# Diagonal and first level of the decayed attention scores as one product, issued in one burst

**Profiler page.** One profiled execution on the slowest core, in us unless ns is written; L12 is line 12 of the kernel. 1 busy time (PEld: TensorE's weight loads), 2 busy tenths in 40 slices (PEclk: granted clock), 3 DMA queues, 4 the chain that ended last, 5 costly groups with the idle time before them and its releaser, 6 DMA issues.

```text
span 968.6 us, 26932 instructions
## 1 busy us (share of the span) xinstructions
PE 939.8 (97%) x11872; PEld 913.1 (94%) x11872; DVE 548.6 (57%) x915; ACT 455.1 (47%) x874; POOL 68.5 (7%) x81
## 2 busy tenths in 40 slices
PE   4689999999999999999999999999999999999998
PEld 3589999999999999999999999999999999999998
DVE  8878686686675866867844444344433433434333
ACT  2547636547456465465465753333333333333332
POOL 1261000000000000000001640000000000000000
PEclk9999999999999999999999999999999999999999
DMA  6453211211303112212006410000000000000000
GB/s 186 96 151 92 58 51 27 57 52 41 92 4 79 52 26 58 51 26 83 3 22 252 158 34 1 25 1 25 0 25 0 24 0 24 0 12 13 1 25 25
DMA packets 15795, 47.25 MB, mean 49 GB/s; under 512 B 2864, under 2 KB 6832, under 8 KB 15696
## 3 DMA queue, kind: packets, MB, share of 16 engines
q1 hardware_dynamic: 13680, 40.85, 14.8%
q0 software_dynamic: 1536, 4.50, 1.6%
q10 hardware_dynamic: 480, 0.40, 0.2%
HBM read 35.71 MB, written 8.85 MB: 46 GB/s over the span
## 4 chain that ended last, share of the span: by engine, by line
PE 92%; DVE 4%; issue 2%; DMA 1%; ACT 1%; SPq 0%; POOL 0%; DVEq 0%; POOLq 0%; ACTq 0%
PE psum L1296 41%; PE psum L1309 40%; PE psum L1064 4%; PE psum L1024 2%; PE psum L1142 1%; PE psum L1107 1%; PE psum L1178 1%; PE psum L1170 1%; DVE arena L683 1%; PE psum L1100 1%; DMA x_raw<-y 0%; DVE arena L716 0%; DMA arena<-r_channels_dram 0%; PE psum L1245 0%; DVE blocks L770 0%
## 5 line engine op out<-in xcount | busy, mean ns | idle before, releaser
L1296 PE MATMUL psum<-x_hi,w_split 128*128 128x384 f32 x1536 | 394.8, 338 | 1.4 <-issue 1.4
L1309 PE MATMUL psum<-g_hi,w_split 128*128 128x384 f32 x1536 | 391.0, 336 | 0.0
L1296 PEld LDWEIGHTS psum<-x_hi,w_split 128*128 128x128 f32 x1536 | 281.2, 189 | 1.5 <-issue 1.5
L1309 PEld LDWEIGHTS psum<-g_hi,w_split 128*128 128x128 f32 x1536 | 276.8, 188 | 0.0
L1296 PE MATMUL psum<-x_lo,w_split 128*128 128x384 f32 x768 | 264.8, 345 | 3.9 <-DVE x_lo L807 3.3
L1309 PE MATMUL psum<-g_lo,w_split 128*128 128x384 f32 x768 | 261.5, 340 | 0.0
L514 ACT ACTIVATE g_hi<-gate 128x384 fp32r<-128x384 f32 x256 | 134.5, 525 | 181.0 <-DVE gate L826 98.4
L831 DVE TENSOR_TENSOR g_lo<-gate,g_hi 128x384 fp32r<-128x384 f32 x256 | 143.6, 561 | 126.0 <-ACT g_hi L514 126.0
L824 DVE TENSOR_TENSOR gate<-expo,psum 128x384 f32<-128x384 f32 x128 | 70.9, 554 | 162.6 <-ACT expo L510 162.6
L1296 PEld LDWEIGHTS psum<-x_lo,w_split 128*128 128x128 f32 x768 | 144.5, 188 | 6.9 <-issue 5.0
L1309 PEld LDWEIGHTS psum<-g_lo,w_split 128*128 128x128 f32 x768 | 144.2, 188 | 2.4
(11 more groups left out here) (94 smaller groups left out, 450.9 us busy)
## 6 DMA issues: line engine op xcount, KB each, us to landing
v_sb<-v_tokens_dram SPq DMA_DIRECT2D x8, 576.0 KB, 3.9
arena<-w_channels_dram SPq DMA_DIRECT2D x14, 288.0 KB, 4.7
arena<-k_channels_dram SPq DMA_DIRECT2D x14, 288.0 KB, 4.7
arena<-r_channels_dram SPq DMA_DIRECT2D x14, 288.0 KB, 4.6
x_scratch<-x_sb SPq DMA_DIRECT2D x7, 576.0 KB, 3.9
arena<-x_scratch SPq DMA_DIRECT2D x1, 4032.0 KB, 13.8
staging<-weights_dram SPq DMA_DIRECT2D x9, 384.0 KB, 3.8
blocks<-weights_dram SPq DMA_DIRECT2D x9, 384.0 KB, 3.1
```

What stands on the lines that cost most here:

```text
L1296: mm = pe.matmul(hidden(f), w_tile(f, lo, m * P), xx, start=n == 0, stop=n == 3 * KT - 1)
L1309: mm = pe.matmul(acc(to, m), w_tile(f, lo, (KT + m) * P), gg, start=f == 0 and n == 0, stop=f == NF - 1 and n == 2)
```

**Starting point.**

| what | value |
|---|---|
| median of 3 runs | 970.16 us (970.12 to 971.32) |
| the profiled execution | 970.43 us, span 968.6 us |
| TensorE busy | 939.8 us, 97% of the span |
| VectorE, ScalarE, GpSimd busy | 548.6, 455.1, 68.5 us |
| the chain that ended last | TensorE 92%, VectorE 4%; L1024 2%, L1064 4% |
| `down` or `up` with no burst ahead of it | 1.56 to 1.59 us on TensorE |
| ScalarE, 128x384 copy; 128x128 copy | 0.53; 0.26 us |
| ScalarE's wait right after the y copies, step 2 | 0.38 us, for L1296 |
| first near burst, level h = 1 of pair 0 | 0.68 us, from 8.54 us on |

**Task.**

```python
# r, k, v, w: (4, 8, 768, 48); u: (8, 48); then two MLPs of 384 -> 2048 -> 384 on 3072 tokens
for t in range(S):
    kt, vt, rt, wt = (k[:, :, t], v[:, :, t], r[:, :, t], w[:, :, t])
    cur = np.einsum('bhd,bhe->bhde', u[None] * kt, vt)
    y[:, :, t] = np.einsum('bhd,bhde->bhe', rt, state + cur)
    state = wt[:, :, :, None] * state + np.einsum('bhd,bhe->bhde', kt, vt)
...
x = np.ascontiguousarray(attn_out.transpose(0, 2, 1, 3)).reshape(B * S, H * D)
h = x @ w_in
g = np.where(h > 0.0, h, alpha * (np.exp(np.minimum(h, 0.0)) - 1.0))
x = g @ w_out                      # first MLP
h = x @ w_in
g = h * (1.0 / (1.0 + np.exp(-1.702 * h)))
return (g @ w_out)                 # second MLP, with its own weights
```

**Patch.** Before, the diagonal takes 48 matmuls of 32 keys by 64 columns (two heads of 32 queries) on `uk` and `r`, and level 1 takes 48 more of 32 columns on `kk` and `r`. After, both are one set of 48 matmuls of 64 columns: the keys operand `near_k` is k at even tokens and u times k at odd ones; the queries are, for odd columns, r itself, and for even columns the copy `near_r`, u times r at the even tokens in storage order (the pairs of slots are interleaved with a stride of two). The mask of the diagonal pick becomes "same pair of tokens, s <= t", and the pick of level 1 is gone. ScalarE makes six copies for `near_k` and four for `near_r` in place of four for `uk`; those for `near_r` stand after the copies of y. Both pairs of heads are done in one burst behind `down(14)`. The tile `staging` for weights is gone; its two places are in the arena, and the order of the first weight loads follows from that.

```diff
-N_UK, N_LEV, N_UPD, N_PICK, N_TREE = U, 12, 12, 7, 6
+N_UK, N_LEV, N_UPD, N_PICK, N_TREE = 10, 12, 12, 6, 6
...
+        near_k = [arena[:, q * UT:(q + 1) * UT].rearrange("p (u t two) -> p u t two", u=2, two=2)[:, :, :, 0] for q in Q_AT]
+        near_r = arena[:, UT:5 * UT].rearrange("p (a two u t) -> p a two u t", a=2, two=2, u=U)
...
-        w1_raw = [expo_flat, gate_flat, staging[:, 0:WF], staging[:, WF:2 * WF], x2_flat[:, 0:WF], spare[:, :]]
+        bonus = [arena[:, Q_AT[1] * UT + z * WF:Q_AT[1] * UT + (z + 1) * WF] for z in range(2)]
+        w1_raw = [expo_flat, gate_flat, *bonus, x2_flat[:, 0:WF], spare[:, :]]
...
-                    act.activation(uk[:, u, :], kk[:, u, :], ACT.Copy, scale=ucol[:, u:u + 1]).then_inc(uk_done, 1)
+                    act.activation(near_k[pair][:, :, 0::2], kk[:, us, 0::2], ACT.Copy).then_inc(uk_done, 1)
+                    for u in range(2):
+                        act.activation(near_k[pair][:, u, 1::2], kk[:, 2 * pair + u, 1::2], ACT.Copy,
+                                       scale=ucol[:, 2 * pair + u:2 * pair + u + 1]).then_inc(uk_done, 1)
+
+                def bonus_r(i, u):
...
+                    act.activation(near_r[:, :, 0, u, 1::2], near_r[:, :, 1, u, 0::2], ACT.Copy,
+                                   scale=ucol[:, u:u + 1]).then_inc(uk_done, 1)
...
                     if more:
-                        for u in range(U):
-                            bonus(i + 1, u)
+                        for pair in range(2):
+                            bonus_k(i + 1, pair)
                     whole(g, 13 + s)
                     y_copy(i, 0)
                     y_copy(i, 2)
+                    if more:
+                        for u in range(U):
+                            bonus_r(i + 1, u)
                     whole(g, 14 + s)
                     split(g + 1, 1 - q)
...
                 first_split()
+                act.wait_ge(wlo_done, 4)
+                bonus_k(1, 1)
+                for u in range(U):
+                    bonus_r(1, u)
...
-                    pick(i, 1)
                     pick(i, 2)
...
-                                pe.matmul(banks[pair][32 * j:32 * j + 32, at:at + 64].rearrange("p (a t) -> p a t", a=2),
-                                          uk[:, u, o:o + 32], r[:, :, u, o:o + 32], start=True, stop=True)
-                    return products(1, banks[2], pair)
+                                to = near_banks(i)[pair][32 * j:32 * j + 32, at:at + 64]
+                                mm = pe.matmul(to.rearrange("p (a b two) -> p a two b", a=2, two=2),
+                                               near_k[pair][:, u % 2, o:o + 32],
+                                               near_r[:, :, :, u, o + 1:o + 32:2], start=True, stop=True)
+                    return mm
...
-                    unit_up(14)
+                    unit(14)
                     if more:
-                        near(i + 1, 0)
-                    unit_down(14)
-                    if more:
-                        near(i + 1, 1)
+                        near(i + 1)
                     unit(15)
...
-    out = [s == t]
+    out = [(s // 2 == t // 2) & (s <= t)]
```

More of the change, by code:

```diff
@@ L28 @@
 PAIRS = GROUPS // 2
-NEAR = (1, 2, 4, 8, 16)
-M_OFF = {h: 32 + 16 * k for k, h in enumerate(NEAR)}
-MASKS = 32 + 16 * len(NEAR)
+FAR = (2, 4, 8, 16)
+M_OFF = {h: 32 + 16 * k for k, h in enumerate(FAR)}
+MASKS = 32 + 16 * len(FAR)
+KK, WW, KT_AT = 0, 5, 6
+R_AT, Q_AT = (2, 4), (1, 3)
 POOL_FIRST, DVE_FIRST, POOL_LAST = 2, 5, 9
-N_UK, N_LEV, N_UPD, N_PICK, N_TREE = U, 12, 12, 7, 6
+N_UK, N_LEV, N_UPD, N_PICK, N_TREE = 10, 12, 12, 6, 6
 N_OFF, N_ASM, N_KT = 4, 4, 3
-DX, DY, PICKS = 1, 2, {1: 3, 2: 4, 4: 5, 8: 6, 16: 7}
+DX, DY, PICKS = 1, 2, {2: 3, 4: 4, 8: 5, 16: 6}
 N_STATE = (11, 10)
@@ L71, in build @@
         x_lo = [sb(f"x_lo{q}", [P, KT * T], F32R) for q in range(2)]
-        arena = sb("arena", [P, 6 * UT])
+        arena = sb("arena", [P, 7 * UT])
         wchunk = sb("wchunk", [P, U, NC])
@@ L80, in build @@
         ucol = sb("ucol", [P, U])
-        staging = sb("staging", [P, 2 * WF])
         spare = sb("spare", [P, WF])
@@ L91, in build @@
         psum = ctx.enter_context(nc.psum_tensor("psum", [P, 8, 512], F32))
[L93 to L98, removed]
+        slots = arena[:, :].rearrange("p (s u t) -> p s u t", s=7, u=U)
+        r = slots[:, R_AT[0]:R_AT[1] + 1:2]
+        kk = slots[:, KK]
+        w = slots[:, WW]
+        kt = arena[:, KT_AT * UT:(KT_AT + 1) * UT]
+        near_k = [arena[:, q * UT:(q + 1) * UT].rearrange("p (u t two) -> p u t two", u=2, two=2)[:, :, :, 0] for q in Q_AT]
+        near_r = arena[:, UT:5 * UT].rearrange("p (a two u t) -> p a two u t", a=2, two=2, u=U)
+        x2 = arena[:, 0:6 * UT].rearrange("p (g n) -> p g n", g=GROUPS)
         wtree = {}
-        at = 5 * UT
+        at = KT_AT * UT
         for m in range(5):
@@ L108, in build @@
         gate_flat, expo_flat = gate[:].rearrange("p f n -> p (f n)"), expo[:].rearrange("p f n -> p (f n)")
-        w1_raw = [expo_flat, gate_flat, staging[:, 0:WF], staging[:, WF:2 * WF], x2_flat[:, 0:WF], spare[:, :]]
-        w2_raw = [staging[:, 0:WF], staging[:, WF:2 * WF]] + [blocks[:, z * WF:(z + 1) * WF] for z in range(3)]
+        bonus = [arena[:, Q_AT[1] * UT + z * WF:Q_AT[1] * UT + (z + 1) * WF] for z in range(2)]
+        w1_raw = [expo_flat, gate_flat, *bonus, x2_flat[:, 0:WF], spare[:, :]]
+        w2_raw = [kt[:, 0:WF], kt[:, WF:2 * WF]] + [blocks[:, z * WF:(z + 1) * WF] for z in range(3)]
         NW1, NW2 = len(w1_raw), len(w2_raw)
@@ L175, in w1_place @@
         def w1_place(f):
-            return f if f < NW1 else 2 + (f - NW1) % TURNS
+            return f if f < NW1 else (4, 5, 2, 3)[(f - NW1) % TURNS]
         def w1_turn(f):
@@ L261, in load_w @@
                     sp.wait_ge(tree_done, (i - 1) * N_TREE + 1)
-                    rows(arena[:, 3 * UT:4 * UT], of_step(w_dram, i), w_in)
+                    rows(arena[:, WW * UT:(WW + 1) * UT], of_step(w_dram, i), w_in)
                 def load_k(i):
                     sp.wait_ge(tr_done, (i - 1) * N_KT + N_KT)
-                    rows(arena[:, 2 * UT:3 * UT], of_step(k_dram, i), k_in)
+                    rows(arena[:, KK * UT:(KK + 1) * UT], of_step(k_dram, i), k_in)
                 def load_r(i):
@@ L270, in load_r @@
                     for a, src in enumerate(of_step(r_dram, i)):
-                        sp.dma_start(arena[64 * a:64 * a + D, a * UT:(a + 1) * UT], src).then_inc(r_in, 16)
+                        sp.dma_start(arena[64 * a:64 * a + D, R_AT[a] * UT:(R_AT[a] + 1) * UT], src).then_inc(r_in, 16)
                 def load_v(i):
@@ L322, in _ @@
                         cols = slice(pair * UT // 2, (pair + 1) * UT // 2)
-                        sp.dma_start(arena[64 * a:64 * a + D, a * UT + pair * UT // 2:a * UT + (pair + 1) * UT // 2],
-                                     r_dram[0, a][:, cols]).then_inc(r_first[pair], 16)
+                        at = R_AT[a] * UT + pair * UT // 2
+                        sp.dma_start(arena[64 * a:64 * a + D, at:at + UT // 2], r_dram[0, a][:, cols]).then_inc(r_first[pair], 16)
                     if pair == 1:
                         sp.wait_ge(cleared_k, 2)
-                        first_pair(arena[:, 2 * UT:3 * UT], k_dram, pair, k_first)
+                        first_pair(arena[:, KK * UT:(KK + 1) * UT], k_dram, pair, k_first)
                     sp.wait_ge(cleared_w, pair + 1)
-                    first_pair(arena[:, 3 * UT:4 * UT], w_dram, pair, w_first)
+                    first_pair(arena[:, WW * UT:(WW + 1) * UT], w_dram, pair, w_first)
                 for level, fs in ((1, (0, 1)), (2, (2,)), (3, (3,)), (4, (4,)), (5, (5,))):
                     sp.wait_ge(upd_first[0], level)
+                    if level == 2:
+                        sp.wait_ge(lev_first[1], 1)
                     for f in fs:
-                        sp.dma_start(w1_raw[f], weights1[f]).then_inc(w1_first[f], 16)
+                        sp.dma_start(w1_raw[w1_place(f)], weights1[f]).then_inc(w1_first[f], 16)
                     if level == 1:
@@ L372, in _ @@
                     for a in range(2):
-                        at = a * UT + pair * UT // 2
+                        at = R_AT[a] * UT + pair * UT // 2
                         pool.memset(arena[:, at:at + UT // 2], 0.0).then_inc(cleared_r, 1)
@@ L403, in _ @@
                 pool.wait_ge(wlo_done, DVE_FIRST)
-                for f in range(NW1, NW1 + DVE_FIRST - 2):
-                    load(f)
-                for f in range(DVE_FIRST, NF - TURNS):
+                load(6)
+                w1_low(DVE_FIRST)
+                pool.wait_ge(wlo_done, DVE_FIRST + 1)
+                load(7)
+                pool.wait_ge(lev_done, lev(1, 0, 1))
+                load(8)
+                load(9)
+                for f in range(DVE_FIRST + 1, NF - TURNS):
                     if f < POOL_LAST:
@@ L420, in _, with bonus_k @@
```

(68 more changed lines are left out.)

**After the run.** Slower: a run takes 1.4% more time than it did.

The kernel after takes 984.64 us (median of 4 runs, 982.96 to 985.94), against 970.14 us before: a ratio of 1.0142, interval 1.0127 to 1.0156. It is slower by 14.5 us; 964.3 us was forecast. The profiled execution took 985.94 us, its span is 984.1 us, 15.5 us more than before. TensorE is busy for 937.8 us (before 939.8), ScalarE for 479.9 (before 455.1).

The account below looks back on a forecast made before the run. TensorE was taken to bound the kernel from the first product with the weights on. 970.2 - 6.4 (merged product) + 2.5 (ScalarE) - 2.0 (start) = 964.3 us, range 961.3 to 967.6.

Parts of the forecast that it names:

- The step that failed: ScalarE, steady steps: four copies of r, 2.12 us, meet waits of 1.65 and 0.38 us; split of x moves 0.1 to 0.3 us.
- The term for ScalarE: Later copies on ScalarE make TensorE stall for x_lo: some 0.35 us in seven steps, 2.5 us given back.
- The rival that was priced at 976 us: ScalarE's copies of r land in full on the split of x: 7 x 2.1 = 14.7 us against 8.4 gained; slower, chance 0.04.
- The merged product: TensorE, six steady steps: one stop of 1.82 us in place of 2.88 us, 1.06 us less each, 6.4 us in all.
- The copies for k: ScalarE, ahead of the y copies: six shorter scaled copies take about 2.35 us in place of four taking 2.12 us.
- The start: Start and step 1: later copies of r delay near, but a pick and a 1.42 us wait go; together 2 us less.

**Why the prediction was wrong.**

**The main cause.** Step i + 1 of the attention now needs u times r, which ScalarE makes between its copies of y and the split of the next x. The load of r starts when the outputs of step i are done and lands about 5 us later; before, nothing read r until some 4 us after it had landed. Now ScalarE stands still for it, 10.5 us in six steps, then copies for 2.24 us, and the x_lo that TensorE needs comes 2.8 to 3.1 us late: 17.6 us of waiting in six steps, against 0.4 us in the worst step before. Behind each wait TensorE then runs for some microseconds at the half level of its clock (1.2 GHz; granted clock 0.55 over 3.6 us of the first), which costs 10.6 us in all. With the wait for r taken away and the copies left, the kernel took 963.5 us; with the copies taken away and the wait left, 964.5 us; with only the wait and the copies added to the kernel before, 997.1 us (one run) against 971.5 us. So the cause is shown by taking it away and by adding it.

**The step that failed.** The prediction set the four copies of r, 2.12 us, against ScalarE's idle time of 1.65 + 0.38 us there, and let the split of x move by 0.1 to 0.3 us. It took for granted that r was in memory when the y copies ended. The rows it needed were in the trace of before, not among those chosen: the load of r is issued at 108.51 us, 2.5 us ahead of the end of the y copies at 111.02 us, and such a load lands 4.6 us after its issue (the median of 14):

```profile
108.51 1.03 SPq L271 DMA_DIRECT2D arena<-r_channels_dram  x2
110.52 0.50 ACT L475 ACTIVATE x_raw<-psum 128x384 f32<-128x384 f32 x1
```

Wait and copies are 2.1 + 2.2 us against a slack of 2.0 us. The term for ScalarE, + 2.5 us in the sum, measured + 17.0 us of waiting and + 10.6 us of clock. The rival that was priced at 976 us (the copies in full on the split in every step) was the right kind of event with the wait and the clock missing from it; it got a chance of 0.04.

**The clock.** No term stood for it. Behind the six waits of 2.8 to 3.1 us the granted clock fell to its half level; behind waits of 0.8 to 1.5 us in the same place, in the runs without the wait or without the copies, it stayed at 1.00. How long a wait has to be is open: in the kernel before with the wait and the copies added nothing was slower behind waits of 2.96 and 2.62 us, and in the kernel after with one tile 64 bytes longer the clock fell behind waits of 2.39 and 2.54 us. That idleness lowers the clock and activity brings it back is also what the Trainium skill says (TensorE: Matmul & The Clock Gate, Part 1: The HAM clock gate); by that, a fall behind a wait is expected, and the trace of after agrees with its 0.55.

**The merged product: right.** One burst of 1.59 us plus 0.2 us at the next product, in place of two of 1.24 us with 0.2 us each: 1.07 us less in each of six steps, 6.4 us, as forecast. Strides of two in weights, queries and PSUM cost nothing that can be seen (1.56 to 1.61 us for 96 records, 2 x 0.81 us before). The Trainium skill says that "any non-contiguous PSUM access pattern significantly slows down matmuls" (SBUF — State Buffer, Door 1: The DMA port swizzle). Here a product that writes every second f32 of PSUM is not slower, and the measurement decides.

**The copies for k: direction right, size wrong.** Forecast were 2.35 us in place of 2.12 us; they take 3.2 us. The two copies of the even tokens write every fourth f32, and one of 384 columns takes 0.91 us (the median of one instruction); a copy of as many columns in whole rows takes 0.60 us, and one of r, which writes every second f32, 0.62 us. The same page and section of the Trainium skill says that SBUF has lines of 16 bytes and that an access pays when it has a line to itself; every fourth f32 is one per line, every second is two, and the trace agrees with it. This 1.1 us per step delays the copies of y, and the chain of the run without the wait for r passes through it, so it is part of the waits of 0.8 to 1.3 us that are left there. It is not needed for the main loss: with the wait and the copies added to the kernel before, whose copies for k are the old ones, the waits for x_lo came to the same 17.6 us.

**The start: right in sum.** At the last outputs of step 1 TensorE is 2.06 us earlier than before (L1205 at 104.77 us, L1178 at 106.83 us); 2 us were forecast. The burst behind near in step 1 (level h = 2) starts 1.2 us earlier (59.05 against 60.23 us), and the wait of 1.42 us ahead of it is gone, as forecast.

**A gain that no term had.** Every nine `up` products take 0.02 us less, some 5 us over 256 units. With one tile lengthened by 64 bytes, which alters nothing but where others lie, they took 1.58 us again and the kernel after took 989.8 us against 984.6 us.

The sum, in spans: waits for x_lo 17.6 less 0.6 before, + 17.0; clock + 10.6; merged product - 6.4; start - 2.0; place - 5.0; together + 14.2 us, of + 15.5 us measured. The remaining 1.3 us are not assigned.

**What to carry to other kernels.**

When work is moved to an earlier place in an engine's queue, look up for each operand when it lands, not only how long the work takes: a load whose landing nobody noticed becomes a wait as soon as its first reader moves. Set wait plus work against the slack of that one place; here either of two 2 us pieces left waits of 0.8 to 1.5 us, and both together cost 20 us more. Price a wait of TensorE of about 3 us with the slow products that may come behind it (here 1.5 to 1.6 us more five times and 2.7 us once, though none behind two such waits of another run). And when a piece of work is moved out of one engine's way, follow it to the next place where something is late: with the copies moved behind the split of x, TensorE waited 9.7 us in eight places ahead of the levels, where the kernel after waits 0.8 us, and the kernel took 972.5 us, no less than before.

**What the hardware did that I had not expected.**

- The granted clock fell after the kernel's six waits of 2.8 to 3.1 us, and after none of eighteen waits of 0.3 to 1.5 us at the same place in three other kernels. In two other kernels it was less regular: it fell after waits of 2.39 and 2.54 us in one kernel and stayed up after waits of 2.96 and 2.62 us in another.
- The granted clock of the profile did not show every slow stretch: in the kernel before, nine products took 3.22 us from 48.26 us on, about twice 1.58 us, where its row for 48 to 52 us reads 1.00.
- A ScalarE copy of 128x384 f32 took 0.60 us with contiguous rows, 0.62 us writing every second column and 0.91 us writing every fourth (medians of one instruction).
- A shift of tiles by 64 bytes moved 0.02 us between `up` and `down`, groups of nine products of 128x384: 1.58 and 1.56 us before, 1.56 and 1.58 us with the longer tile, 1.56 and 1.56 us after, 1.58 and 1.56 us after with the longer tile. Between the two kernels after this is some 5 us, nearly what the merged product was to bring (6.4 us). In the kernel before the sum of the two groups did not change, and its 3.3 us more lie elsewhere. Why is open.
